# One parameter array, fewer warming products, and a split of the gate-column scaling between ScalarE and GpSimd in an attention and mixture-of-experts kernel

## Chip, core and metric

The kernel runs on one core of one Trainium2 chip. The metric is the device time of one execution in microseconds (us); the execution that was profiled has a span (first to last recorded instruction) that is a little shorter than its own time. The engines are TensorE (PE; its weight loads are PEld), VectorE (DVE), ScalarE (ACT), GpSimd (POOL) and SyncE (SP), which only issues transfers.

## Reference

All arrays are float32. A linear attention without softmax is followed by two top-1 expert layers over 2304 tokens of width 512.

```python
kv  = einsum('bhsd,bhse->bhde', k, v)            # 4 batches, 8 heads, 576 tokens, 64 wide
out = einsum('bhsd,bhde->bhse', q, kv)
rms = sqrt(mean(out*out, axis=-1) + 1e-6)
x   = out / rms * g_norm                         # then heads side by side: x is 2304 x 512

# layer 1: only tokens with x @ w_skip > 0; layer 2: all tokens, capacity 576 per expert
logits = x @ w_gate                              # 8 experts
e      = argmax(logits); gate_w = softmax(logits)[e]
y      = gate_w * (relu(x @ w1[e]) @ w2[e])      # 512 -> 1024 -> 512
# layer 1: x + y; layer 2: y
```

## The kernel before

The program is written engine by engine: each engine has its own instruction list in a fixed order, and counters (semaphores) that one engine raises and another waits for order the work between them. Nothing is reordered at run time, so an engine that waits holds back all that stands behind it in its list.

**Attention, first stage (keys and values).** For each of the 4 batches TensorE forms `k^T v` for the 4 pairs of heads (`keys_values`, line 1175, 80 instructions). ScalarE and VectorE copy the two halves of the result from PSUM into the tile `kvx` (`kv_low` line 627, `kv_high` line 811). TensorE turns it (`turn_kv`, line 1186), ScalarE copies the turned form (`kv_turned`, line 634, tile `kvt`), and TensorE multiplies it with `gw`, the gate matrix scaled by `g_norm` (`gate_columns`, line 1194). VectorE copies these 136 columns beside the others in `kvx` (line 817). `gw` is made by VectorE (line 806) from `gates` and `gcol`, once the six small transfers of parameters that ScalarE's queue issues (lines 617 to 623) have all landed: the semaphore `params` must reach 96. Batches 0 and 1 are done ahead of everything else; batches 2 and 3 are worked in between the output tiles, after tiles 2 and 5 (`MADE`), with their turning after 3 and 6 (`TURNED`) and their gate columns after 4 and 7 (`GATED`).

**Attention, second stage (18 output tiles of 128 tokens).** For tile `t` TensorE multiplies the queries with `kvx` into one of three PSUM buffers `o_ps[t % 3]` (`outputs`, line 1209), 128 output columns and 34 gate columns for each pair of heads. ScalarE squares the output columns (`squares`, line 640, tile `sq`), VectorE sums them by head (`sums`, line 821, tile `ms`), ScalarE takes the root (`roots`, line 645), and VectorE takes the reciprocal (line 826) and multiplies: the outputs into `xa` (`norm`, line 831, 128x512) and the gate columns into `glt` (line 834, 128x136). The second product raises `o_free`, for which TensorE waits before it writes that PSUM buffer again, three tiles later. GpSimd multiplies `xa` with `g_norm` (line 523, tile `g8`) and SyncE stores three tiles at a time. After every third tile VectorE sums the gate columns over the heads (`logit_sums`, line 842, tile `lg`). VectorE's list goes: sums of tile t, norm of tile t - 1, and after every third norm the logit sums.

TensorE issues products of two constant matrices that nobody reads (`keep_warm`, line 1161; one product is two instructions): 20 ahead of the first keys and values, 24 between the gate columns of batch 0 and the keys and values of batch 1, 3 after each output tile that has no other work behind it (tiles 0, 1 and 8 to 16), and 30 after the last.

**Routing and experts.** From the logits VectorE works out which token goes to which expert (`route`), TensorE builds the table of row numbers, GpSimd gathers the rows of the first experts from `x_dram`, and the expert products follow, about 460 us long, with the weights split into a high and a low part by ScalarE, VectorE and GpSimd.

SyncE's queue issues the large transfers at the start in this order: keys and values of batch 0 in two halves, of batch 1, queries of the first pair of batches in two pieces, keys and values of batches 2 and 3, queries of the second pair, and the first expert's `w1`.

Of the kernel before, what the change touches and what calls it, by code (L numbers as in the profile page):

```python
# [8 lines left out]
ALU = mybir.AluOpType  # L9
# [3 lines left out]
P = 128  # L13
# [3 lines left out]
BLOCK = 192  # L17


def build(nc, shape, q, k, v, g_norm, w_skip, w_gate, w1, w2, w_gate2, w1b, w2b, out):  # L20
# [13 lines left out]
    GH = 2 * E + 1  # L34
    GC = 2 * GH
# [3 lines left out]
    CHUNK = 3  # L39
# [92 lines left out]
    SM = HS + 4 * L1.n * 4  # L132
# [41 lines left out]
    KVW = P + GC  # L174
# [4 lines left out]
    glt = at("glt", 2 * KV, [P, NT, NH, GH])  # L179
# [4 lines left out]
    ATT = SM + PAIRS * KVW * 4  # L184
# [32 lines left out]
    gates = const("gates", [KC, GH])  # L217
    gw = const("gw", [PAIRS, GC])
    gcol = const("gcol", [1])
    eps = const("eps", [1])  # L220
    g8 = const("g8", [HD])
    none = const("none", [1], I32)


# [32 lines left out]
    with ctx:  # L257
        psum = ctx.enter_context(nc.psum_tensor("bank", [P, 8 * 512], F32))
        bank = [psum[:, n * 512:(n + 1) * 512] for n in range(8)]
        HID, SMALL, TR, Y = bank[0:3], bank[3], bank[4:6], bank[6:8]  # L260
        o_ps = [psum[:, n * 512:(n + 2) * 512].rearrange("p (m c) -> p m c", m=PAIRS) for n in (0, 2, 6)]
# [9 lines left out]
        def sem(name):  # L271
            return ctx.enter_context(nc.semaphore(name))
# [4 lines left out]
        consts, params = sem("consts"), sem("params")  # L277
# [4 lines left out]
        o_done, sq_done, summed, rooted, o_free = (sem(n) for n in ("o_done", "sq_done", "summed", "rooted", "o_free"))  # L282
        normed, scaled = sem("normed"), sem("scaled")
        x_out, spare_out = sem("x_out"), sem("spare_out")
        shifted, exped = sem("shifted"), sem("exped")
        counted, offs_done, hot_sb, spread_sb = sem("counted"), sem("offs_done"), sem("hot_sb"), sem("spread_sb")
# [99 lines left out]
        def _(sp):  # L386
            def load_kv(b, pairs, landed):
                for tile, t in ((kin[b], k), (vin[b], v)):
                    sp.dma_start(tile[:, pairs, :], t[b][:, pairs, :]).then_inc(landed, 16)
# [22 lines left out]
            def overflow_weights(L, e, m, n):  # L412
                sp.wait_ge(ov_out, (n + 1) * (16 * OT))
                sp.dma_start(ov_w1[:], L.w1[bass.ds(e, 1)].rearrange("a (c p) f -> p (a c) f", p=P)).then_inc(ov_w, 16)
                sp.dma_start(ov_w2[:], L.w2[bass.ds(e, 1)].rearrange("a (c p) d -> p (a c) d", p=P)).then_inc(ov_w, 16)

            load_kv(0, slice(0, PAIRS // 2), kv_first)
            load_kv(0, slice(PAIRS // 2, PAIRS), kv_in[0])
            load_kv(1, slice(0, PAIRS), kv_in[1])
# [60 lines left out]
        def _(pool):  # L480
            G = nc.gpsimd
# [34 lines left out]
                    out=x_dram, out_offset=bass.IndirectOffsetOnAxis(ap=none[:], axis=0),  # L516
                    in_=xa[:, NT - 1, :], in_offset=None, bounds_check=N - 1, oob_is_err=False).then_inc(ov_out, 16)

            pool.wait_ge(params, 16 * 6)
            for t in range(NT):  # L520
                pool.wait_ge(normed, t + 1)
                row = xa[:, t, 0:D].rearrange("p (h d) -> p h d", h=NH)
                G.tensor_tensor(row, row, g8[:].unsqueeze(1).to_broadcast([P, NH, HD]), ALU.mult).then_inc(scaled, 1)

            def split_w1(g):
                for c in range(KC // 2):
# [87 lines left out]
        @block.scalar  # L614
        def _(act):
            A = nc.scalar
            act.dma_start(gates[:, :, 0:E], w_gate.rearrange("(c p) e -> p c e", p=P)).then_inc(params, 16)
            act.dma_start(gates[:, :, E], w_skip.rearrange("(c p) -> p c", p=P),
                          allow_slow_non_contiguous=True).then_inc(params, 16)
            act.dma_start(gates[:, :, E + 1:GH], w_gate2.rearrange("(c p) e -> p c e", p=P)).then_inc(params, 16)  # L620
            for a in range(2):
                act.dma_start(gcol[a * HD:(a + 1) * HD, :], g_norm.rearrange("(d a) -> d a", a=1)).then_inc(params, 16)
            act.dma_start(g8[:], g_norm.rearrange("(a d) -> a d", a=1).to_broadcast([P, HD])).then_inc(params, 16)

            def kv_low(b):
                act.wait_ge(kv_done, b + 1)
# [9 lines left out]
            def squares(t):  # L636
                act.wait_ge(o_done, t + 1)
                if t >= 2:
                    act.wait_ge(summed, t - 1)
                A.activation(sq[t % 2][:].rearrange("p (m c) -> p m c", m=PAIRS), o_ps[t % 3][:, :, 0:P],  # L640
                             ACT.Square).then_inc(sq_done, 1)

            def roots(t):
                act.wait_ge(summed, t + 1)
                A.activation(rstd[:, t, :], ms[:, t, :], ACT.Sqrt, bias=eps[:], scale=1.0 / HD).then_inc(rooted, 1)
# [5 lines left out]
                kv_turned(b)  # L651
            for t in range(NT):
                squares(t)
                if t in MADE:
                    kv_low(MADE.index(t) + 2)
                if t in TURNED:
                    kv_turned(TURNED.index(t) + 2)
                roots(t)
# [123 lines left out]
        def _(dve):  # L782
# [16 lines left out]
            steps = Steps()  # L799


            dve.wait_ge(params, 16 * 6)
            dve.wait_ge(consts, 3)
            for a in range(2):
                half = slice(a * HD, (a + 1) * HD)
                V.tensor_scalar(gw[half, :, a * GH:(a + 1) * GH], gates[half, :, :], gcol[half, 0:1], None,
                                ALU.mult).then_inc(gw_sb, 1)

            def kv_high(b):
# [14 lines left out]
            def norm(t):  # L824
                dve.wait_ge(rooted, t + 1)
                steps.then(V.reciprocal(rstd[:, t, :], rstd[:, t, :]))
                inv = rstd[:, t, :].rearrange("p (m a) -> p m a", a=2).unsqueeze(3)
                if t == NT - 1:
                    dve.wait_ge(ov_out, 16 * OT)
                    dve.wait_ge(spare_out, 16)  # L830
                V.tensor_tensor(xa[:, t, 0:D].rearrange("p (m a d) -> p m a d", m=PAIRS, a=2),
                                o_ps[t % 3][:, :, 0:P].rearrange("p m (a d) -> p m a d", a=2),
                                inv.to_broadcast([P, PAIRS, 2, HD]), ALU.mult).then_inc(normed, 1)
                V.tensor_tensor(
                    glt[:, t, :, :].rearrange("p (m a) c -> p m a c", a=2),
                    o_ps[t % 3][:, :, P:KVW].rearrange("p m (a c) -> p m a c", a=2),
                    inv.to_broadcast([P, PAIRS, 2, GH]), ALU.mult).then_inc(o_free, 1)

            def logit_sums(n):
                tiles = slice(n * CHUNK, (n + 1) * CHUNK)  # L840
                dve.wait_ge(o_free, (n + 1) * CHUNK)
                last = V.tensor_reduce(lg[:, tiles, 0:GH], glt[:, tiles, :, :].rearrange("p t h c -> p t c h"), AX.X,
                                       ALU.add)
                if n == NCH - 1:
                    steps.then(last)
# [310 lines left out]
        def _(pe):  # L1156
            T = nc.tensor

            def keep_warm(ps, products):
                for _ in range(products):  # L1160
                    T.matmul(ps[:, 0:P], ident[:], ones[:], start=True, stop=True)  # L1161
# [36 lines left out]
            def outputs(t):  # L1198
                u, j = divmod(t, J)
                if j == 0:  # L1200
                    pe.wait_ge(mg_sb, 2 * (u + 1))
                    pe.wait_ge(q_in[u][0], 16)
                elif j == FIRST:
                    pe.wait_ge(q_in[u][1], 16)
                if t >= 3:
                    pe.wait_ge(o_free, t - 2)
                for m in range(PAIRS):
                    for a in range(2):
                        last = T.matmul(o_ps[t % 3][a * HALF:(a + 1) * HALF, m, 0:KVW], qin[u][:, j, m, a * HALF:(a + 1) * HALF],  # L1209
                                        kvx[2 * u + a][:, m, :], start=True, stop=True)  # L1210
                last.then_inc(o_done, 1)
# [5 lines left out]
            keys_values(0, high_pairs)  # L1217
            turn_kv(0)
            gate_columns(0)
            keep_warm(bank[5], 24)  # L1220
            keys_values(1, range(PAIRS))
            turn_kv(1)
            gate_columns(1)
            for t in range(NT):
                outputs(t)
                for b in range(2, NB):
                    if t == MADE[b - 2]:
                        keys_values(b, range(PAIRS))
                    if t == TURNED[b - 2]:
                        turn_kv(b)  # L1230
                    if t == GATED[b - 2]:
                        gate_columns(b)
                if t not in (*MADE, *TURNED, *GATED) and t + 1 < NT:
                    keep_warm(bank[4], 3)
            keep_warm(bank[4], 30)

            def offsets(L):
# [231 lines left out]
            overflow.run(L2, overflow_products, overflow.ask(L2))  # L1469


_INS = ["q", "k", "v", "g_norm", "moe_w_skip", "moe_w_gate", "moe_w1", "moe_w2", "moe2_w_gate", "moe2_w1", "moe2_w2"]


# [25 lines left out]
```

## Time and profile before

| what | value |
|---|---|
| median of three runs | 576.02 us (574.98 to 576.98) |
| the profiled execution, its own time | 573.11 us |
| its span | 571.4 us |
| TensorE busy | 535.0 us, 94% of the span |
| VectorE, ScalarE, GpSimd busy | 59%, 47%, 29% |
| mean granted TensorE clock | 0.954 of full |
| share of TensorE in the chain that ended last | 83% |

A granted clock of 1.00 is 2.4 GHz and 0.50 is 1.2 GHz. Start times are in us from the start of the span. An engine can be busy with work that nobody waits for, the warming products above all, so a share of busy time says little here by itself. The chain that ended last is followed back from the last instruction, at each step to what released it.

### The profile page before, as it was taken

The numbers are of one execution on the slowest core, as the hardware profiler recorded it, in microseconds if no ns is written. First come the engines' busy times: TensorE is split into PE (matmuls) and PEld (weight loads), VectorE is DVE, ScalarE is ACT, GpSimd is POOL, SyncE is SP. The second block draws the span as 40 slices with busy tenths as digits, with TensorE's granted clock in tenths as the row PEclk, the third lists the DMA queues.
The fourth block names the chain that finished last, engine by engine and source line by source line (L and its number), as shares of the span: only waits on it lengthen the run. The fifth ranks groups of instructions, "written<-read, shape, count | busy, mean of one in ns | idle before, by whom it ended". The sixth has DMA issues, their size and how long they took to land.

```text
span 571.4 us, 9689 instructions
## 1 busy us (share of the span) xinstructions
PE 535.0 (94%) x3686; PEld 480.3 (84%) x3687; DVE 335.0 (59%) x760; ACT 268.4 (47%) x597; POOL 165.2 (29%) x165
## 2 busy tenths in 40 slices
PE   6199999999999999999989999999999999999993
PEld 6188888899999999999877979899897979898882
DVE  0003889878688788788685565535362645546430
ACT  1002445186576577577530364535352555545420
POOL 6001463413624633643503023040221303031101
PEclk9678999899999999999978799999999999999997
DMA  8990453399558576761022976463636355511000
GB/s 305 417 417 8 141 237 116 92 387 340 177 221 292 181 254 243 249 234 51 20 27 53 376 286 205 166 230 136 211 80 248 101 175 200 170 40 42 13 20 16
DMA packets 42515, 102.47 MB, mean 179 GB/s; under 512 B 11579, under 2 KB 11579, under 8 KB 41440
## 3 DMA queue, kind: packets, MB, share of 16 engines
q1 hardware_dynamic: 34976, 86.24, 42.3%
q0 software_dynamic: 5600, 15.48, 8.3%
q8 instruction: 33, 0.54, 0.4%
q10 hardware_dynamic: 1888, 0.07, 0.2%
q14 instruction: 18, 0.15, 0.1%
HBM read 89.77 MB, written 13.59 MB: 181 GB/s over the span
## 4 chain that ended last, share of the span: by engine, by line
PE 83%; DMA 6%; DVE 5%; issue 2%; ACT 1%; POOL 1%; ACTq 1%; POOLq 0%; DVEq 0%
PE bank L1286 10%; PE bank L1304 7%; PE bank L1352 6%; PE bank L1354 6%; PE bank L1353 6%; PE bank L1290 6%; PE bank L1291 6%; PE bank L1292 6%; PE bank L1267 5%; PE bank L1288 4%; DMA g<-in_g_norm 4%; PE bank L1209 3%; PE bank L1321 3%; PE bank L1306 3%; PE bank L1161 3%; DMA rows<-x_dram,rows_of 3%
## 5 line engine op out<-in xcount | busy, mean ns | idle before, releaser
L1045 DVE TENSOR_TENSOR w2l<-w2raw,w2h 128x512 fp32r<-128x512 f32 x128 | 88.3, 690 | 31.1 <-ACT w2h L677 29.5
L1286 PE MATMUL bank<-xt,w1h 128*128 128x384 f32 (+5 forms) x320 | 91.7, 365 | 0.0
L1288 PE MATMUL bank<-xt,w1l 128*128 128x192 f32 (+5 forms) x320 | 79.6, 249 | 0.0
L677 ACT CAST w2h<-w2raw 128x512 fp32r<-128x512 f32 x128 | 78.2, 613 | 0.0
L559 POOL DMA_INDIRECT out_rows<-yrow,rows_of x23 | 24.5, 1066 | 178.2 <-ACT yrow L740 178.2
L1290 PE MATMUL bank<-xt,w1h 128*128 128x384 f32 (+6 forms) x224 | 69.3, 309 | 1.3 <-issue 1.3
L1304 PE MATMUL bank<-hx,w2h 128*128 128x384 f32 (+5 forms) x256 | 69.3, 353 | 0.1
L1291 PE MATMUL bank<-xt,w1h 128*128 128x384 f32 (+6 forms) x224 | 69.2, 309 | 0.0
L1292 PE MATMUL bank<-xt,w1l 128*128 128x384 f32 (+6 forms) x224 | 69.1, 308 | 0.0
L663 ACT CAST w1h<-w1raw 128x1024 fp32r<-128x1024 f32 x64 | 64.8, 1053 | 0.0
L1288 PEld LDWEIGHTS bank<-xt,w1l 128*128 128x128 f32 x320 | 63.6, 199 | 0.0
L528 POOL TENSOR_TENSOR w1l<-w1raw,w1h 128x1024 fp32r<-128x1024 f32 x16 | 38.9, 2452 | 83.9 <-ACT w1h L663 83.9
L1286 PEld LDWEIGHTS bank<-xt,w1h 128*128 128x128 f32 x320 | 62.7, 196 | 0.2
L1029 DVE TENSOR_TENSOR w1l<-w1raw,w1h 128x1024 fp32r<-128x1024 f32 x48 | 58.1, 1240 | 7.4 <-ACT w1h L663 7.4
L1306 PE MATMUL bank<-hx,w2l 128*128 128x192 f32 (+5 forms) x256 | 61.5, 240 | 0.0
L1352 PE MATMUL bank<-w2h,hx 128*128 128x512 f32 (+2 forms) x144 | 58.1, 403 | 0.0
L551 POOL DMA_INDIRECT rows<-x_dram,rows_of x39 | 44.9, 1150 | 44.2 <-DVE rows_of L935 33.0
L1354 PE MATMUL bank<-w2h,hx 128*128 128x512 f32 (+2 forms) x144 | 56.8, 394 | 0.0
L1353 PE MATMUL bank<-w2l,hx 128*128 128x512 f32 (+2 forms) x144 | 56.8, 394 | 0.0
L1306 PEld LDWEIGHTS bank<-hx,w2l 128*128 128x128 f32 x256 | 48.9, 191 | 0.0
L1161 PE MATMUL bank<-ones,ident 128*128 128x128 f32 x306 | 45.2, 311 | 3.7 <-POOL ident L486 3.7
L1304 PEld LDWEIGHTS bank<-hx,w2h 128*128 128x128 f32 x256 | 48.1, 188 | 0.4 <-DVE yt L1071 0.3
(174 smaller groups left out, 934.0 us busy)
## 6 DMA issues: line engine op xcount, KB each, us to landing
w1raw<-in_moe_w SPq DMA_DIRECT2D x16, 2048.0 KB, 9.3
w2raw<-in_moe_w SPq DMA_DIRECT2D x16, 2048.0 KB, 9.9
x_dram<-xa SPq DMA_DIRECT2D x6, 792.0 KB, 4.0
kin<-in_k SPq DMA_DIRECT2D x3, 1152.0 KB, 19.5
vin<-in_v SPq DMA_DIRECT2D x3, 1152.0 KB, 21.7
qin<-in_q SPq DMA_DIRECT2D x2, 1536.0 KB, 24.1
qin<-in_q SPq DMA_DIRECT2D x2, 768.0 KB, 20.9
kin<-in_k SPq DMA_DIRECT2D x2, 576.0 KB, 5.6
```

The lines of the kernel that those rows point to most:

```text
L677: A.copy(w2h[:, f, :], w2raw[g % 2][:, f, :]).then_inc(w2_hi, 1)
L1045: V.tensor_tensor(w2l[:, f, :], w2raw[g % 2][:, f, :], w2h[:, f, :].bitcast(F32), ALU.subtract)\
L1286: T.matmul(hidden[:, 0:2 * n].rearrange("p (s n) -> p s n", s=2), w1h[:, c, cols], xt[:, :, c, 0:n], start=(c == 0), stop=False)
L1288: last = T.matmul(ps, w1l[:, c, cols], xth[:, c, 0:n], start=False, stop=(c == KC - 1))
L1290: T.matmul(ps, w1h[:, c, cols], xth[:, c, 0:n], start=(c == 0), stop=False)
L1291: T.matmul(ps, w1h[:, c, cols], xtl[:, c, 0:n], start=False, stop=False)
L1292: last = T.matmul(ps, w1l[:, c, cols], xth[:, c, 0:n], start=False, stop=(c == KC - 1))
L1304: T.matmul(Y[d % 2][:, 0:2 * n].rearrange("p (s n) -> p s n", s=2), w2h[:, f, cols], ht[:, :, f, 0:n], start=(f == 0), stop=False)
L1306: last = T.matmul(Y[d % 2][:, 0:n], w2l[:, f, cols], hth[:, f, 0:n], start=False, stop=(f == FC - 1))
L1352: T.matmul(Y[r % 2][0:n, :], high, w2h[:, f, :], start=(f == 0), stop=False)
L1353: T.matmul(Y[r % 2][0:n, :], high, w2l[:, f, :], start=False, stop=False)
L1354: last = T.matmul(Y[r % 2][0:n, :], low, w2h[:, f, :], start=False, stop=(f == FC - 1))
```

## The change

Four things are done:

- On the host the two gate matrices, `w_skip` and `g_norm` are laid out as one array `by_row` of 128 rows of 133 float32, and SyncE loads it into one tile `given` with one transfer that stands ahead of all others on its queue. The six transfers on ScalarE's queue are gone. `gates`, `gcol` and `g8` are now parts of `given`.
- The 24 warming products ahead of batch 1's keys and values are gone, and the 3 after an output tile become 1.
- ScalarE copies the 136 gate columns of a tile, unscaled, from PSUM to one of two buffers `graw` (`gate_sums`, behind `squares`). GpSimd multiplies them with the reciprocal root into `glt`, ahead of its product with `g_norm`. VectorE's product of line 834 is gone.
- TensorE waits for `normed` and `graw_sb` in place of `o_free`; the logit sums wait for GpSimd's `glt_sb`.

```diff
+            sp.dma_start(given[:], by_row[:, :]).then_inc(params, 16)
             load_kv(0, slice(0, PAIRS // 2), kv_first)
...
-            pool.wait_ge(params, 16 * 6)
+            pool.wait_ge(params, 16)
             for t in range(NT):
                 pool.wait_ge(normed, t + 1)
+                pool.wait_ge(graw_sb, t + 1)
+                inv = rstd[:, t, :].rearrange("p (m a) -> p m a", a=2).unsqueeze(3)
+                G.tensor_tensor(glt[:, t, :, :].rearrange("p (m a) c -> p m a c", a=2),
+                                graw[t % 2][:].rearrange("p m (a c) -> p m a c", a=2),
+                                inv.to_broadcast([P, PAIRS, 2, GH]), ALU.mult).then_inc(glt_sb, 1)
                 row = xa[:, t, 0:D].rearrange("p (h d) -> p h d", h=NH)
...
-            act.dma_start(gates[:, :, 0:E], w_gate.rearrange("(c p) e -> p c e", p=P)).then_inc(params, 16)
-            act.dma_start(gates[:, :, E], w_skip.rearrange("(c p) -> p c", p=P),
-                          allow_slow_non_contiguous=True).then_inc(params, 16)
-            act.dma_start(gates[:, :, E + 1:GH], w_gate2.rearrange("(c p) e -> p c e", p=P)).then_inc(params, 16)
-            for a in range(2):
-                act.dma_start(gcol[a * HD:(a + 1) * HD, :], g_norm.rearrange("(d a) -> d a", a=1)).then_inc(params, 16)
-            act.dma_start(g8[:], g_norm.rearrange("(a d) -> a d", a=1).to_broadcast([P, HD])).then_inc(params, 16)
...
+            def gate_sums(t):
+                if t >= 2:
+                    act.wait_ge(glt_sb, t - 1)
+                A.copy(graw[t % 2][:], o_ps[t % 3][:, :, P:KVW]).then_inc(graw_sb, 1)
...
                 squares(t)
+                gate_sums(t)
...
-                V.tensor_tensor(
-                    glt[:, t, :, :].rearrange("p (m a) c -> p m a c", a=2),
-                    o_ps[t % 3][:, :, P:KVW].rearrange("p m (a c) -> p m a c", a=2),
-                    inv.to_broadcast([P, PAIRS, 2, GH]), ALU.mult).then_inc(o_free, 1)
 
             def logit_sums(n):
-                dve.wait_ge(o_free, (n + 1) * CHUNK)
+                dve.wait_ge(glt_sb, (n + 1) * CHUNK)
...
                 if t >= 3:
-                    pe.wait_ge(o_free, t - 2)
+                    pe.wait_ge(normed, t - 2)
+                    pe.wait_ge(graw_sb, t - 2)
...
             gate_columns(0)
-            keep_warm(bank[5], 24)
             keys_values(1, range(PAIRS))
...
                 if t not in (*MADE, *TURNED, *GATED) and t + 1 < NT:
-                    keep_warm(bank[4], 3)
+                    keep_warm(bank[4], 1)
```

## Rows read from the trace of the kernel before

**Rows 1.** Chain that ended last, 0 to 50 us: start us, us, what.

```profile
4.01 20.30 DMA g<-in_g_norm
...
24.91 0.44 DVE kvx L811
25.40 1.13 PE bank L1186 x4
26.55 0.59 ACT kvt L634
27.19 1.92 PE bank L1194 x8
29.11 8.09 PE bank L1161 x48
37.20 3.53 PE bank L1175 x80
...
41.24 0.67 PE bank L1186 x4
...
44.04 1.75 PE bank L1209 x16
45.79 1.58 PE bank L1161 x6
...
49.05 0.87 PE bank L1161 x6
49.91 1.25 PE bank L1209 x16
```

**Rows 2.** Timeline, keys and values of batch 0: start us, us, engine, line, operation.

```profile
10.06 3.58 PE L1175 MATMUL bank<-vin,kin 128*64 128x64 f32 x80
```

**Rows 3.** SyncE's issues at 0.90, 4.16 and 6.76 us: KB, us to landing.

```profile
kin<-in_k SPq DMA_DIRECT2D x1, 576.0 KB, 4.1
...
vin<-in_v SPq DMA_DIRECT2D x1, 1152.0 KB, 13.3
...
vin<-in_v SPq DMA_DIRECT2D x1, 1152.0 KB, 21.7
```

**Rows 4.** Stretches: busy us of each engine, granted clock (PEclk), DMA share, GB/s.

```profile
17.50:24.30 6.80, 0.00 (x0) 0.00 (x0) 0.00 (x0) 0.00 (x0) 0.00 (x0) 0.50 1.01 423
...
41.50:44.90 3.40, 2.33 (x24) 1.98 (x24) 0.30 (x1) 0.59 (x1) 0.00 (x0) 0.98 0.45 175
...
69.77:86.78 17.01, 17.01 (x177) 14.21 (x177) 15.31 (x35) 7.18 (x16) 10.57 (x9) 1.00 0.58 231
```

**Rows 5.** Timeline of VectorE and GpSimd over the output tiles.

```profile
66.94 0.85 DVE L842 TENSOR_REDUCE lg<-glt 128x51 f32<-128x408 f32 x1
...
79.00 0.69 DVE L831 TENSOR_TENSOR xa<-bank,rstd 128x512 f32<-128x512 f32 x1
...
79.77 1.28 POOL L523 TENSOR_TENSOR xa<-xa,g 128x512 f32<-128x512 f32 x1 [0.87 <-DVE xa L831]
79.93 0.85 DVE L842 TENSOR_REDUCE lg<-glt 128x51 f32<-128x408 f32 x1
...
81.52 0.69 DVE L831 TENSOR_TENSOR xa<-bank,rstd 128x512 f32<-128x512 f32 x1
...
83.25 0.69 DVE L831 TENSOR_TENSOR xa<-bank,rstd 128x512 f32<-128x512 f32 x1
...
86.30 0.85 DVE L842 TENSOR_REDUCE lg<-glt 128x51 f32<-128x408 f32 x1
...
91.58 0.87 DVE L842 TENSOR_REDUCE lg<-glt 128x51 f32<-128x408 f32 x1
```

**Rows 6.** Groups by line and shape: busy us, mean ns of one, idle before.

```profile
L834 DVE TENSOR_TENSOR glt<-bank,rstd 128x136 f32<-128x136 f32 x18 | 5.2, 289 | 0.0
...
L571 POOL COPY turn<-ident 128x512 f32<-128x512 f32 x1 | 1.6, 1601 | 0.0
L572 POOL COPY turn<-gates 128x32 f32<-128x32 f32 x1 | 0.2, 203 | 0.0
```

More of the change, by code:

```diff
@@ L17, with build @@
 BLOCK = 192
-def build(nc, shape, q, k, v, g_norm, w_skip, w_gate, w1, w2, w_gate2, w1b, w2b, out):
+def build(nc, shape, q, k, v, by_row, w1, w2, w1b, w2b, out):
     NB, NH, SEQ, HD = shape
@@ L183, in build @@
     assert KV + 3 * D * 4 <= SM - R1
-    ATT = SM + PAIRS * KVW * 4
+    graw = [at(f"graw{u}", SM + (PAIRS * KVW + u * PAIRS * GC) * 4, [P, PAIRS, GC]) for u in range(2)]
+    ATT = SM + (PAIRS * KVW + 2 * PAIRS * GC) * 4
     ms = at("ms", ATT, [P, NT, NH])
@@ L216, in build @@
     blocks = const("blocks", [max(L1.region, L2.region) // BLOCK])
-    gates = const("gates", [KC, GH])
+    given = const("given", [KC * GH + 1 + HD])
+    gates = given[:, 0:KC * GH].rearrange("p (c g) -> p c g", c=KC)
+    gcol, g8 = given[:, KC * GH:KC * GH + 1], given[:, KC * GH + 1:KC * GH + 1 + HD]
     gw = const("gw", [PAIRS, GC])
-    gcol = const("gcol", [1])
     eps = const("eps", [1])
-    g8 = const("g8", [HD])
     none = const("none", [1], I32)
@@ L281, in build @@
         mg_done, mg_sb, gw_sb = sem("mg_done"), sem("mg_sb"), sem("gw_sb")
-        o_done, sq_done, summed, rooted, o_free = (sem(n) for n in ("o_done", "sq_done", "summed", "rooted", "o_free"))
+        o_done, sq_done, summed, rooted = (sem(n) for n in ("o_done", "sq_done", "summed", "rooted"))
         normed, scaled = sem("normed"), sem("scaled")
+        graw_sb, glt_sb = sem("graw_sb"), sem("glt_sb")
         x_out, spare_out = sem("x_out"), sem("spare_out")
@@ L517, in _ @@
                     in_=xa[:, NT - 1, :], in_offset=None, bounds_check=N - 1, oob_is_err=False).then_inc(ov_out, 16)
-            pool.wait_ge(params, 16 * 6)
+            pool.wait_ge(params, 16)
             for t in range(NT):
                 pool.wait_ge(normed, t + 1)
+                pool.wait_ge(graw_sb, t + 1)
[3 more added lines that the diff above has]
+                                inv.to_broadcast([P, PAIRS, 2, GH]), ALU.mult).then_inc(glt_sb, 1)
                 row = xa[:, t, 0:D].rearrange("p (h d) -> p h d", h=NH)
-                G.tensor_tensor(row, row, g8[:].unsqueeze(1).to_broadcast([P, NH, HD]), ALU.mult).then_inc(scaled, 1)
+                G.tensor_tensor(row, row, g8.unsqueeze(1).to_broadcast([P, NH, HD]), ALU.mult).then_inc(scaled, 1)
             def split_w1(g):
@@ L799, in _ @@
             steps = Steps()
-            dve.wait_ge(params, 16 * 6)
+            dve.wait_ge(params, 16)
             dve.wait_ge(consts, 3)
@@ L805, in _ @@
                 half = slice(a * HD, (a + 1) * HD)
-                V.tensor_scalar(gw[half, :, a * GH:(a + 1) * GH], gates[half, :, :], gcol[half, 0:1], None,
+                V.tensor_scalar(gw[half, :, a * GH:(a + 1) * GH], gates[half, :, :], gcol[half, :], None,
                                 ALU.mult).then_inc(gw_sb, 1)
@@ L1469, in _ @@
             overflow.run(L2, overflow_products, overflow.ask(L2))
-_INS = ["q", "k", "v", "g_norm", "moe_w_skip", "moe_w_gate", "moe_w1", "moe_w2", "moe2_w_gate", "moe2_w1", "moe2_w2"]
+_INS = ["q", "k", "v", "by_row", "moe_w1", "moe_w2", "moe2_w1", "moe2_w2"]
 def kernel(**inputs):
@@ L1484 @@
     by_pair = dict(inputs)
+    gates = np.concatenate([inputs["moe_w_gate"], inputs["moe_w_skip"][:, None], inputs["moe2_w_gate"]], axis=1)
+    gains = inputs["g_norm"]
+    by_pair["by_row"] = np.concatenate([gates.reshape(-1, P, gates.shape[1]).transpose(1, 0, 2).reshape(P, -1),
+                                        np.tile(gains, P // d)[:, None], np.tile(gains, (P, 1))], axis=1)
     by_pair["q"] = inputs["q"].reshape(b // 2, 2, h // 2, 2, half, s // half, d).transpose(0, 3, 6, 5, 2, 1, 4)\
```

## The prediction

> **What bounds the kernel now.** I read the chain that ended last first, over the attention stage that the change touches. From 4.01 to 24.31 us it is one transfer, the broadcast of `g_norm` into `g8`, the sixth of ScalarE's small ones [rows 1]. Keys and values of batch 0 had been finished at 13.64 us (10.06 + 3.58) [rows 2], so TensorE stands idle for over ten microseconds, because VectorE's first instruction waits for `params` and the copy `kvx` stands behind it. Then comes batch 0's turning and gate product, then 8.09 us of warming products that stand ahead of batch 1's keys and values on TensorE though nobody reads them. The first output tile starts at 44.04 us [rows 1].
>
> The stretches say what the idle time does to the clock: 0.50 granted from 17.5 to 24.3 us, after TensorE had stopped at 13.64. They also show TensorE busy for all 17.01 us of the output tiles from 69.77 on, at 1.00, with VectorE busy for 15.31 of them [rows 4]. That busy share is in good part warming products: 0.87 of them against 1.25 us of real work in a tile [rows 1]. So in the output stage TensorE's list and VectorE's list run at nearly the same pace, 6.37 us for three tiles (86.30 - 79.93) [rows 5]. From the last logit sums (91.58) on the order is fixed: routing, gather, experts. I found nothing there that holds on to an absolute time. The transfers of SyncE's first list are all in long before the routing starts. So what the last logit sums gain, the end gains.
>
> **Part 1: parameters in one transfer, 24 products gone.** The new transfer has 128 rows of 532 bytes, 68 KB, first on the queue. The nearest price is the first keys' 576 KB at 4.1 us from issue [rows 3]; 68 KB cannot need more in the same place, and nobody asks for them before 13.64. Ends: nothing on the path if it lands by then, the old 20.3 us if a transfer of parameters is as slow in any place. I take nothing. Its issue moves SyncE's other issues later by some 0.45 us, and six transfers of small pieces leave; for the landing of batch 1's values these roughly cancel, and I keep 17.5 us (4.16 + 13.3) [rows 3]. The start of batch 0's products is held by the 20 warming products until 10.06, so the half microsecond is hidden there.
>
> The new order of events, with the full-clock durations of [rows 1] while the clock is still up: copy `kvx` 13.64 + 0.44 and handover, 14.1; turning 0.67, 14.8; copy `kvt` 0.59, 15.4; gate product 1.1 (its 1.92 at half clock over the 1.7 that the turning shows), 16.6. TensorE is free at 16.6 and waits for batch 1's values until 17.5. What was hidden behind the parameters is then the next limit, but only 0.9 us of it. Keys and values of batch 1 take 3.53 us at full clock. From 13.64 to 17.5 TensorE has done little, as in 41.5 to 44.9, where it was busy for 2.33 of 3.40 us and after which its next products ran at the lower level (outputs 1.75 against 1.25 us, six warming instructions 1.58 against 0.87) [rows 1, 4]. So I expect part of these 80 instructions at 1.2 GHz. The trace has none at that level. Bounds: nothing more, or twice the time, 3.5 us more. The turning rises by a factor of 1.7 (1.13 against 0.67), and the level rose again within some microseconds of dense work (0.66 mean over the 8.09 us); I take 1.2 us more. So 17.5 + 3.53 + 1.2 = 22.25. From there to the first output tile it was 44.04 - 40.73 = 3.31 us [rows 1]. The first output tile starts at 25.55 us: **18.5 us earlier**.
>
> Data for what follows: batch 2's values land at 28.5 us (6.76 + 21.7) [rows 3] and are asked for after three tiles, near 31. That is the tightest; batch 3 and the last queries, next in the same queue, have more than 5 us to spare.
>
> **Part 2: the output stage.** Up to the second logit sums (44.04 to 66.94 = 22.90 us) [rows 1, 5] TensorE's real work for batches 2 and 3 leads. Only the products behind tiles 0 and 1 go: two thirds of 1.58 and of 0.87, 1.63 us [rows 1]. The outputs of the first tiles I leave at the price they had.
>
> VectorE loses 0.29 us a tile [rows 6] and could use it only if nothing else takes its place. GpSimd now has two products a tile. The long one is 1.27 us [rows 5]. The short one has 136 elements and is not in the trace. Bounds: in proportion to the long one, 0.34 us; along the line through the two copies (203 ns at 32, 1601 at 512) [rows 6], 0.51. The line from the short copy to the long product gives 0.44; I take 0.45. So 1.72 us a tile on GpSimd, and the norms, which followed each other at 1.73 us (83.25 - 81.52) [rows 5], would now follow at about 1.4 to 1.6. GpSimd falls behind inside a group of three, and VectorE's logit sums wait for the third short product. Group by group: GpSimd starts 0.08 us after a norm (79.69 to 79.77), does short, long, short, long, short, and 0.06 later the logit sums start; from their start to the end of the next norm it is 82.21 - 79.93 = 2.28 us [rows 5]. One group is 0.08 + 3 x 0.45 + 2 x 1.27 + 0.06 + 2.28 = **6.31 us** against 6.37. The relief is given back as a wait. GpSimd's slack hid it before; for VectorE the wait is new, and sums of the next tile and the next norm, for which TensorE and SyncE wait, are queued behind it.
>
> After the last norm it costs more. The last two norms follow each other closely, and the interval between the last two logit sums was only 5.28 us (91.58 - 86.30) [rows 5]; by the same count it becomes 6.31.
>
> Sum from the first output tile to the last logit sums: 22.90 - 1.63 + 0.59 (first waits: 0.08 + 0.45 + 0.06) = 21.86; the next interval 6.31 + 0.21 for a copy of gate columns; three of 6.31. That is 47.3 us, against 91.58 - 44.04 = 47.54 [rows 1, 5]: 0.2 us gained. With 0.34 and 0.51 for the short product the 15 or so of them on the path give 1.6 us less and 0.9 more.
>
> ScalarE's copy of 136 columns costs less than the 0.59 us of 512 columns [rows 1] and runs while VectorE sums the squares just made, 0.69 us; if that cover went, it would be at most 0.3 us a tile. Its wait for GpSimd is two tiles back. The store of the last three tiles follows the last long product, which ended 1.27 us after the logit sums began before and does so still.
>
> The page GPSIMD Engine Reference of the Trainium skill, section 3.1 Elementwise, prices such a product at about 2.6 cycles an element; as an estimate 136 elements would be 0.29 us plus dispatch, and the group then 5.9 us or a little more. The long product's 1.27 us is more than that rule's 1.11 for 512, so the row is the safer guide.
>
> **Sum.** 18.5 + 0.2 = 18.7 us; I take off 0.2 for a clock that may be a little lower somewhere. The profiled execution's 573.11 us becomes 554.6. That execution was 2.9 us faster than the median of the runs; against 576.02 the forecast is **557.5 us**.
>
> **Rivals.**
> 1. *The clock stays low through the output stage.* For: TensorE would be busy for 3 x (1.25 + 0.29) = 4.6 of 6.3 us, 74%, where it had been busy throughout at 1.00; in 41.5 to 44.9 it was busy for 69% and the level fell [rows 4]. Against: those were short products with gaps. Price if it holds for the whole stage: 16 outputs at 0.5 (8 us) less the slack of the late tiles (10 x 0.4), two more keys and values (2.4) and twice turning and gates (2.5), 9 us: 566.5. If it holds only in late tiles, a tile is 1.75 + 0.53 = 2.28 on TensorE, 6.8 a group against 6.3, 2 us in all: 559.5. By the page TensorE: Matmul & The Clock Gate, "What's actually happening", the lower level is the default and activity releases it; it speaks against taking warming products away, and by it this rival would be the forecast.
> 2. *VectorE's relief is kept.* If GpSimd kept up, 18 x 0.29 = 5.2 us more: 552.3. Against: the count above; even with no backlog the third short product has to be awaited. A middle case, short product 0.34 us and no loss in batch 1's products, gives 1.6 + 1.2: 554.7.
> 3. *The parameters are late all the same*, so the change does not do what it says: landing 20.3 us after issue, at 21.2, the chain of batch 0 and 1 starts there. 0.3 + 0.26 + 0.44 + 1.13 + 0.65 + 1.95 + 3.6 + 3.3 later, at 32.9, come the outputs, 11.1 us earlier than before: 565.
> 4. *Slower: GpSimd becomes the bound.* If a product that broadcasts along its innermost axis runs far worse than the long one, the stage is GpSimd's. With g us for it the last logit sums come near 25.55 + 6.6 + 3g + 5 x (4.96 + 3g); that passes 91.58 at g = 1.9. With 2.1 us it would be 579 us. Against: that is over the price of a product nearly four times as long [rows 5].
>
> **How the numbers follow.** Forecast (555.5 to 559.5) 0.58; clock 0.20, mostly 559.5 to 562; relief kept, wholly or in the middle case, 0.14; parameters or batch 2's data late 0.05; slower 0.03. The range 554 to 562 leaves out about 0.07 below and 0.11 above. Within 0.3% (1.7 us, what a measurement of this kernel can tell from no change) only a cancelling of 18 us would fall: 0.01. Faster 0.96, slower 0.03.
>
> **What would show it.** First output tile at about 25.5 us and no transfer in the chain before it but batch 1's values; 80 instructions of batch 1 longer than 3.53 us at a granted clock under 1; logit sums of VectorE waiting for GpSimd six times; groups of three at 6.3 us; short products near 0.45 us. Wrong if the clock stays at 0.50 beyond the first tiles, if the short product is far from 0.45, or if the gather does not move up with the last logit sums.

## The result and the profile after

The changed kernel took 549.1 us (median of four runs, 546.5 to 551.95) against 575.75 for the kernel before on the same chip: ratio 0.9536, 95% interval 0.947 to 0.9602, faster by 26.7 us. In two further rounds, each beside the kernel before, it was 553.3 (ratio 0.9601, 0.9555 to 0.9647) and 550.5 (0.9547, 0.9508 to 0.9587). All 16 runs have a median of 551.5 us; 40 runs of the kernel before, in the four later rounds, one of 574.75. Medians below are of all runs of a kernel, while ratios and intervals leave out one run each of p3_one and p7_late that lay more than 1.5% above the fastest of its kernel (without them their medians are 544.8 and 547.25 us). The profiled execution took 551.95 us, the slowest of its four.

The page of the profile after, its span and the granted clock in 40 slices: TensorE's idle stretch from 13.64 to 25.40 us [rows 1, 2] is gone, and with it the low clock of slices 2 to 4, which the kernel before granted at 0.6 to 0.8.

```profile
span 550.2 us, 9548 instructions
...
PEclk9999997999999999999977999999999999999998
```

The chain that ended last (start us, us, what). It answers to [rows 1]: no parameter transfer and no 8 us of products. Batch 1's 80 instructions follow batch 0's gate product directly, at full clock, and the first output tile starts at 24.58 us and not at 44.04. The last line is new in the chain: 22 warming products (44 instructions) ahead of the first gathered rows took 7.89 us, mostly at half clock, and became the limit there. In p3_one the transfer of these rows stands there instead, and the stretch from the last logit sums to the first expert product takes 20.7 us.

```profile
16.66 1.08 PE bank L1198 x8
17.74 3.53 PE bank L1179 x80
...
24.58 1.35 PE bank L1214 x16
...
82.11 7.89 PE bank L1165 x44
```

The two transfers, KB and us from issue to landing, answer to [rows 3]: the parameters need 1.8 us, and batch 1's values (issued at 4.19) land at 15.7 us, not at 17.5. That time differs between executions: in 12 of the 15 profiles with the one array this transfer needs 11.4 to 11.7 us, in p5_open12 12.2, and in p1_params and p3_fill 13.2 and 13.5, as in the kernel before.

```profile
given<-in_by_row SPq DMA_DIRECT2D x1, 66.5 KB, 1.8
...
vin<-in_v SPq DMA_DIRECT2D x1, 1152.0 KB, 11.5
```

And the same transfer in p1_params:

```profile
vin<-in_v SPq DMA_DIRECT2D x1, 1152.0 KB, 13.2
```

One group of three tiles in the timeline, beside [rows 5]. VectorE's logit sums wait 0.53 us for GpSimd's short product and 1.12 us the last time. GpSimd itself is not behind there: it had been idle for 1.33 and 0.60 us before two of these short products. From one logit sums to the next it is 6.41 and 6.39 us, then 5.78.

```profile
52.11 0.84 DVE L846 TENSOR_REDUCE lg<-glt 128x51 f32<-128x408 f32 x1 [0.53 <-POOL glt L528]
...
53.69 0.69 DVE L839 TENSOR_TENSOR xa<-bank,rstd 128x512 f32<-128x512 f32 x1
...
54.45 0.42 POOL L528 TENSOR_TENSOR glt<-graw,rstd 128x136 f32<-128x136 f32 x1 [1.33 <-DVE xa L839]
54.48 1.32 PE L1214 MATMUL bank<-kvx,qin 128*64 128x162 f32 x16 [1.10 <-issue]
54.83 1.09 POOL L532 TENSOR_TENSOR xa<-xa,given 128x512 f32<-128x512 f32 x1
...
58.07 0.42 POOL L528 TENSOR_TENSOR glt<-graw,rstd 128x136 f32<-128x136 f32 x1 [0.60 <-DVE xa L839]
...
58.52 0.86 DVE L846 TENSOR_REDUCE lg<-glt 128x51 f32<-128x408 f32 x1 [0.53 <-POOL glt L528]
...
64.91 0.86 DVE L846 TENSOR_REDUCE lg<-glt 128x51 f32<-128x408 f32 x1 [0.53 <-POOL glt L528]
...
70.69 0.87 DVE L846 TENSOR_REDUCE lg<-glt 128x51 f32<-128x408 f32 x1 [1.12 <-POOL glt L528]
```

The way from one logit sums to the next can be added up from the same timeline: logit sums, sums and norm on VectorE 2.27 us (52.11 to 54.38), 0.10 until TensorE, which had waited for that norm, begins the next output tile, 1.32 for the tile, 0.67 for its squares on ScalarE, 1.52 for sums and norm, 0.53 for the short product. That is 6.41 us, with no long product in it.

Stretches (busy us of each engine, granted clock, DMA share, GB/s), beside [rows 4]: full clock to the end of the output tiles, half clock for most of 82 to 90 us.

```profile
17.00:24.00 7.00, 5.79 (x99) 4.90 (x98) 0.73 (x2) 0.95 (x2) 0.00 (x0) 1.00 1.00 424
...
48.00:70.70 22.70, 20.00 (x204) 16.68 (x205) 17.68 (x36) 11.66 (x30) 16.42 (x24) 1.00 0.52 206
...
82.00:90.00 8.00, 8.00 (x46) 7.88 (x46) 7.40 (x20) 0.00 (x0) 5.11 (x5) 0.62 0.29 78
```

Where the 21.2 us between the two profiled spans (571.4 and 550.2) came from:

| part | before | after | difference |
|---|---|---|---|
| start to first output tile | 44.04 | 24.58 | -19.46 |
| first output tile to last logit sums | 47.54 | 46.11 | -1.43 |
| last logit sums to first expert product | 20.73 | 21.56 | +0.83 |
| first expert product to the end | 459.1 | 458.0 | -1.15 |

### The profile page after: what moved, and what is told of

Read it like the earlier page. It is cut to its first block, busy times and chain, and to the rows that moved or that the text cites. A ratio compares the mean times of both kernels' runs of the same rounds, so it can differ in the third digit from the quotient of the medians.

```text
span 550.2 us, 9548 instructions
## 1 busy us (share of the span) xinstructions
PE 520.2 (95%) x3594; PEld 465.8 (85%) x3595; DVE 332.6 (60%) x742; ACT 271.9 (49%) x615; POOL 167.9 (31%) x183
## 4 chain that ended last, share of the span: by engine, by line
PE 81%; POOL 6%; issue 5%; DVE 4%; DMA 2%; ACT 1%; POOLq 0%; DVEq 0%
PE bank L1290 10%; PE bank L1308 7%; PE bank L1356 6%; PE bank L1358 6%; PE bank L1357 6%; PE bank L1294 6%; PE bank L1295 6%; PE bank L1296 6%; PE bank L1271 5%; PE bank L1292 4%; PE bank L1325 3%; POOL xa L532 3%; PE bank L1310 3%; PE bank L1165 3%; DMA rows<-x_dram,rows_of 2%
## 5 line engine op out<-in xcount | busy, mean ns | idle before, releaser
L1290 PE MATMUL bank<-xt,w1h 128*128 128x384 f32 (+5 forms) x320 | 89.9, 360 | 0.0
L1043 DVE SCALAR_TENSOR_TENSOR hx<-bank,hx 128x256 fp32r<-128x256 f32 (+3 forms) x88 | 29.5, 366 | 28.9 <-ACT hx L690 28.7
## 6 DMA issues: line engine op xcount, KB each, us to landing
qin<-in_q SPq DMA_DIRECT2D x2, 768.0 KB, 20.6
```

What stands on the lines that cost most here:

```text
L1290: T.matmul(hidden[:, 0:2 * n].rearrange("p (s n) -> p s n", s=2), w1h[:, c, cols], xt[:, :, c, 0:n], start=(c == 0), stop=False)
```

## The experiments

Two quantities are used below. Half-clock time of an execution is worked out from its mean granted clock: 2 x (1 - clock) x span. The stage of the output tiles is read from the first output tile's start to the start of the last logit sums.

### The parts, one after another

**p1_params**: the change with 24 and 3 warming products and VectorE's scaling put back, so only the one parameter array is left.

```diff
+            keep_warm(bank[5], 24)
...
-                    keep_warm(bank[4], 1)
+                    keep_warm(bank[4], 3)
```

and GpSimd's short product and ScalarE's copy replaced by the old product of line 834.

> The kernel before with the one parameter array alone (24 and 3 warming products, VectorE scales the gate columns). Forecast's steps: the parameters land early and the 24 products still stand ahead of batch 1, so batch 0's gate product ends at 16.6 to 17.7 us, the products take about 7 us at full clock, the first output tile starts near 31 us, 13 us earlier than before: ratio near 0.977. Rival (the clock carries much of the gain): the idle stretch goes and with it some 17 us at half clock of which 1 to 4 us are on the path, and later stretches stay as they are; then also near 0.977, but with the first output tile at 31 us and a granted clock of 0.98. GpSimd's long product: if its fall from 1.27 to 1.09 us comes from the place of its factors in the new tile, it is 1.09 here; if from the short product ahead of it, 1.27.

**p2_no24**: p1_params without the 24 products.

> As p1_params, and without the 24 warming products. Forecast: the first output tile at 25.5 us, with batch 1's keys and values partly at half clock (1.2 us more). The profile after suggests 24.6 us and full clock. Ratio to before: 0.966 to 0.968 if only the path counts; lower if the runs lose fewer half-clock stretches later on.

**p3_one**: p2_no24 with 1 product after a tile and not 3. It is the whole change but the split of the gate columns.

> As p2_no24, with 1 warming product after a tile in place of 3, VectorE still scaling the gate columns. Forecast: TensorE no longer sets the pace, VectorE's own 5.97 us for three tiles does, so this kernel is up to 2 us faster than p2_no24 and not slower than the whole change. Rival (VectorE's relief pays): the whole change is faster than this one by 2 us or more. If fewer products let the clock fall, the stage gets longer than in p2_no24 and its granted clock goes under 1.

**p4_split3**: the whole change, but with 3 products after a tile.

> As the changed kernel, with 3 warming products after a tile as before. Forecast: TensorE at 2.12 us a tile and GpSimd's chain at 6.3 to 6.4 us a group are level, so 1 to 2 us slower than the changed kernel (tiles 0 and 1 and the handovers), and no faster than p2_no24: the split alone buys nothing. Rival: the split alone is worth 3 us or more against p2_no24.

All four ran on one chip, beside the kernel before at 574.5 us:

| kernel | median us | ratio (95%) | first tile | output stage |
|---|---|---|---|---|
| p1_params | 555.7 | 0.967 (0.963 to 0.972) | 29.55 | 48.29 |
| p2_no24 | 548.9 | 0.954 (0.949 to 0.958) | 25.36 | 48.17 |
| p3_one | 545.1 | 0.947 (0.943 to 0.951) | 23.85 | 44.90 |
| p4_split3 | 554.4 | 0.963 (0.958 to 0.967) | 24.92 | 49.92 |

The array alone brings 18.8 us, where its path is 14.5 us shorter (44.04 - 29.55). The 24 products bring 6.8, the products after a tile 3.8, though there the intervals of the two ratios overlap. The split costs: 5.4 us from p2_no24 to p4_split3, of which the output stage shows 1.75 and the expert stage below 5.3. The direction of all four was as the forecast's mechanism has it, the sizes of the medians were not.

The 3.8 us can't be put down to the products alone: the output stage of p3_one is 3.3 us shorter than that of p2_no24, but 3.1 of these lie ahead of its first logit sums (11.73 against 14.82 us), where the first tiles of p2_no24 ran at half clock (2.43 us for the first, against 1.32 in p3_one). Among the late tiles two products fewer changed a group of three from 6.40 and 6.37 us to 6.38 and 6.29. With one product TensorE waits for VectorE between late tiles (0.36 and 0.86 us in p3_one), so there the products that were taken away became waits.

The rows of p4_split3 (TensorE, start us, us) also give the price that was missing before: 80 instructions of batch 1 with half clock in them, 4.97 against 3.58 us for those of batch 0, and an output tile at half clock, 2.43 us.

```profile
16.62 4.97 PE L1179 MATMUL bank<-vin,kin 128*64 128x64 f32 x80
...
24.92 2.43 PE L1214 MATMUL bank<-kvx,qin 128*64 128x162 f32 x16 [0.39 <-DVE kvx L825]
```

And GpSimd's long product is already short in p1_params, with no short product ahead of it (busy us, mean ns of one, idle before):

```profile
L527 POOL TENSOR_TENSOR xa<-xa,given 128x512 f32<-128x512 f32 x18 | 19.6, 1092 | 48.4 <-DVE xa L833 48.4
```

### The spread of times

**after_again**: the changed kernel unaltered.

> The changed kernel once more, unaltered, for more pairs of time and granted clock. The theory formed after the result: its executions differ by stretches of about 3.4 us at 1.2 GHz, so span minus half of the time at half clock is the same, 535 to 536 us, in all of them, and the times spread over some 5 us. Rival: the spread has another cause (transfers, GpSimd); then span minus half of the half-clock time spreads as the times do.

553.3 us, six runs from 548.2 to 554.4. Their granted clock goes from 0.983 to 0.963, half-clock time from 18.6 to 40.9 us. Span minus half of it lies between 532.3 and 537.2: a spread of 4.9 us against 6.2 in the times, and not the constant that I expected. A likely reason is that half-clock time in which nothing waits for TensorE costs nothing; no run separates it. Over the 16 runs of the changed kernel time and half-clock time go together with a slope of 0.32 and a correlation of 0.94. That is a correlation over three rounds of runs, not an experiment on the clock.

The expert stage, which no kernel here changes, shows it without the path: from the first expert product to the end it took 453.6 to 460.0 us over the 16 profiled executions, with 13 to 28 us of half-clock time in it (summed over stretches of 1 us). The slope is 0.43 us for each us, the correlation 0.87:

| profile | expert stage | half-clock us in it |
|---|---|---|
| before | 459.1 | 28.3 |
| p4_split3 | 460.0 | 25.9 |
| p7_late | 459.5 | 25.4 |
| changed | 458.0 | 21.9 |
| after_again | 455.5 | 18.6 |
| p2_no24 | 454.7 | 17.0 |
| p3_one | 453.6 | 16.2 |
| p1_params | 454.5 | 13.2 |

The table, with the other profiles, holds more. In the eight profiles with the one array and the split this stage took 455.5 to 460.0 us, 458.0 on average, with 18 to 26 us of half-clock time; in the seven with the array and without the split it took 453.6 to 456.3, 454.8 on average, with 13 to 19. No kernel changes a line of it. The difference lies mostly in half-clock stretches in the middle of the stage, some 180 to 240 us behind the first expert product. Since the kernel before has no split and 459.1 us, the split alone can't be what causes them.

### Fewer warming products still

**p5_open12**: p3_one with `keep_warm(bank[4], 12)` in place of 20 at the start.

> p3_one with 12 in place of 20 opening products. Theory: keys and values of batch 0 then start near 8.5 us and not at 10.1 to 11.2, batch 0's gate product ends near 15, and batch 1 starts when its values land, near 15.7: 1 to 1.5 us faster than p3_one (545.1). Rival: the level falls during the first stage, as less is done, and costs 1 to 2 us back in batch 1 or in the first tiles.

551.4 us (0.958, 0.954 to 0.962), the rival's side and more than its price: 5 to 6 us slower than p3_one in its two rounds on other chips (545.1 and 546.2; ratios 0.947 and 0.950). All six runs lay between 550.6 and 552.8 us, with granted clocks of 0.963 to 0.969. Of the 5.8 us between the two profiled spans (548.8 and 543.0), 2.8 lie ahead of the first output tile (26.64 against 23.85) and 1.9 in the output stage. TensorE waited 1.86 us for batch 1's values, and then everything to the second tile ran at half clock:

```profile
16.48 5.53 PE L1177 MATMUL bank<-vin,kin 128*64 128x64 f32 x80 [1.86 <-DMA vin<-in_v]
...
24.33 1.92 PE L1196 MATMUL bank<-gw,kvt 128*128 128x34 f32 x8 [0.68 <-ACT kvt L631]
```

**p6_none**: p3_one with no product after a tile (`pass` in place of `keep_warm(bank[4], 1)`).

> p3_one with no warming product after a tile. If the clock rival of the forecast holds anywhere, it is here: TensorE is busy for 12 of some 18 us of the late tiles, granted clock under 1 there, and a tile at 2.4 us on TensorE: 2 to 4 us slower than p3_one. Theory without it: the same as p3_one within 1 us, since VectorE sets the pace.

548.6 us (0.952, 0.946 to 0.958), 2.4 to 3.5 us above p3_one's two rounds where the same within 1 us was expected; by the intervals it is not clearly slower. The clock stayed at full in the late tiles with TensorE busy for 15.63 of 21.5 us, 73% (stretch, columns as above). Its output stage, 46.1 us, was 1.2 us longer than p3_one's, all of it ahead of the second logit sums, where the clock was low at the start (0.72 from 24 to 35 us). The late groups kept their 6.38 and 6.31 us.

```profile
50.00:71.50 21.50, 15.63 (x179) 13.04 (x178) 19.55 (x47) 9.10 (x20) 11.71 (x12) 1.00 0.54 218
```

### The wait for GpSimd

**p7_late**: the changed kernel with logit sums one tile later.

```diff
-                if t >= 1 and t % CHUNK == 0:
+                if t > 1 and t % CHUNK == 1:
                     logit_sums(t // CHUNK - 1)
```

> The changed kernel with the logit sums of a group of three asked for one tile later on VectorE, so that they no longer wait for GpSimd (all but the last). Forecast's mechanism: a group then falls from 6.4 to 5.2 to 5.6 us, and only the last logit sums still wait: 2 to 3 us faster than the changed kernel on the same chip, with intervals between logit sums under 5.8 us. Rival (ScalarE's or GpSimd's own chain sets the group): no change, groups stay at 6.4.

548.0 us (0.950, 0.944 to 0.955), beside after_again at 553.3. That is more than was expected, and more than the same edit brought between p9_fill_late and p10_fill below. The logit sums (VectorE's timeline) wait for GpSimd only once, a group takes 5.75 us (67.28 - 61.53) and not 6.4, and the last interval 4.23. The profile of p9_fill_late has the same intervals, 5.75 to 5.78 and 4.23:

```profile
61.53 0.83 DVE L846 TENSOR_REDUCE lg<-glt 128x51 f32<-128x408 f32 x1
67.28 0.85 DVE L846 TENSOR_REDUCE lg<-glt 128x51 f32<-128x408 f32 x1
71.51 0.87 DVE L846 TENSOR_REDUCE lg<-glt 128x51 f32<-128x408 f32 x1 [1.11 <-POOL glt L528]
```

So the wait is what takes VectorE's relief back, and ScalarE's chain does not set the group at 6.4 us.

**p8_pad**: the changed kernel with three unused columns ahead of `g8` in the parameter tile.

```diff
-    given = const("given", [KC * GH + 1 + HD])
+    given = const("given", [KC * GH + 4 + HD])
```

> The changed kernel with g8 three columns further on in the parameter tile (column 72, byte 288, and not column 69, byte 276). In every kernel with the new tile GpSimd's long product took 1.09 us, with or without a short product ahead of it, where the kernel before has 1.27. If it is the place of g8 in memory, it goes back towards 1.27 us here and the groups of three lengthen from 6.4 by up to 0.4 us (two long products stand in the chain of a group, where GpSimd is behind). If it is anything else of the new tile, it stays at 1.09.

One execution, 555.8 us, read for its profile and not for its time. The kernel gives each of these tiles a multiple of 32 bytes, and 133 and 136 columns both take 544, so no other tile moves. The long product is back at its old price, the short one unchanged at 415 ns (groups by line: busy us, mean ns):

```profile
L532 POOL TENSOR_TENSOR xa<-xa,given 128x512 f32<-128x512 f32 x18 | 22.9, 1275 | 0.0
```

But the groups did not lengthen: logit sums at 55.13, 61.55 and 67.95 us, 6.42 and 6.40 apart. Only the last interval rose, from 5.8 to 6.00, with a wait of 1.35 us. Even at 1.27 us the long product is not in the chain of a group, except the last, where the norms follow each other closely and GpSimd does fall behind.

### Products in TensorE's waits

Seven single products stand between the steps of batches 0 and 1:

```diff
+            keep_warm(bank[7], 1)
             turn_kv(0)
+            keep_warm(bank[7], 2)
             gate_columns(0)
             keys_values(1, range(PAIRS))
+            keep_warm(bank[4], 1)
             turn_kv(1)
+            keep_warm(bank[4], 2)
             gate_columns(1)
+            keep_warm(bank[4], 1)
```

**p9_fill_late**: p7_late with them.

> p7_late with seven single warming products in the gaps in which TensorE waits for ScalarE and VectorE between the keys and values, the turning and the gate products of batches 0 and 1. Theory: they lie in waits of 0.4 to 0.7 us and cost nothing, and the level no longer falls between 17 and 32 us, where up to 10 us at half clock cost up to 4.5 us (p7_late: first second-logit sums at 50.0 us, the changed kernel 45 to 46): median 543 to 545, with first output tile at 24.2 to 24.9 us and full clock to 70 us. Rival: the gaps are too few to matter and some executions still have the low stretch; then the median stays at 548.

**p10_fill**: the changed kernel with them.

> The changed kernel with the same seven products and nothing else. Theory: the first stage is the same in every execution, the spread of times comes only from later stretches, and the median is some 2 us under that of the changed kernel (549 to 553 in two rounds of runs). Against p9_fill_late it is 3 to 4 us slower, the price of the logit sums' wait for GpSimd.

549.6 us (0.955, 0.950 to 0.960) and 550.9 (0.956, 0.952 to 0.961). Neither expectation held: p9_fill_late was to come at 543 to 545, p10_fill some 2 us under the changed kernel and 3 to 4 above p9_fill_late. The output stage of p9_fill_late was the shortest of all, 43.74 us, and its last logit sums came at 67.26 us, 3.1 before those of p10_fill. Of that 1.3 us arrived in the median. In the profiles p9_fill_late's expert stage took 460.0 us against 458.0.

### The split, on one chip, and the products again

**after_third**: the changed kernel.

> The changed kernel a third time, beside p3_again on one chip. Two rounds of runs gave 549.1 and 553.3 us and ratios of 0.954 and 0.960. Theory: 549 to 553 again, span minus half of the half-clock time 535 to 537.

**p3_again**: p3_one.

> p3_one unaltered: all of the change but the split of the gate columns. Theory: its last logit sums come 1.2 us sooner after the first tile than in the changed kernel (44.9 against 46.1), so it is 1 to 3 us faster than after_third on the same chip. Rival: the 4 to 8 us by which it was faster than the changed kernel's runs came from the draw of half-clock stretches alone; then the two medians are within 1 us.

**p3_fill**: p3_one with the seven products.

> p3_one with the seven products in TensorE's waits of the first stage. Theory: no half-clock stretch before 70 us in any execution, first tile at 23.5 to 24.3 us; median like p3_again or up to 1.5 us faster. Rival: the stretches only move to a later place; same median, same mean clock.

550.5 us (0.9547, 0.9508 to 0.9587), 546.2 (0.9501, 0.9454 to 0.9548) and 545.5 (0.9469, 0.9433 to 0.9505). The two kernels without the split are 4 to 5 us faster than the changed kernel on one chip, where 1 to 3 were expected; the intervals of after_third and p3_again overlap a little, those of after_third and p3_fill do not. Span minus half of the half-clock time was to be 535 to 537 us in after_third and lay between 533.2 and 539.3. Over both rounds p3_one's ten runs have a median of 545.8 us against 551.5 for the 16 of the changed kernel, with 22.5 and 27.4 us of mean half-clock time. It is the better version, with or without the seven products. Of its 5.7 us the output stage accounts for 1.2 (44.90 against 46.11) and the expert stage for some 3 (on average 454.0 against 456.7 in their own profiles); where the rest lies the profiles don't show. That the seven products keep the clock up is refuted: in p3_fill's profile the level fell all the same, during batch 1's keys and values (stretch), after a wait of 0.87 us for their values (landed at 17.8), and the first tile came at 26.14 us.

```profile
18.00:22.00 4.00, 4.00 (x64) 3.35 (x66) 0.00 (x0) 0.00 (x0) 0.00 (x0) 0.57 1.00 426
```

## Why the prediction missed

The forecast was 557.5 us, the median 549.1, 8.4 lower. The miss adds up: first tile at 24.58 and not 25.55 (1.0 us); output stage 46.11 and not 47.3 (1.2); the rest of the profiled execution 0.5; and 5.75 from how profiled executions stand to medians. Of the output stage's 1.2 us, 1.1 lie ahead of the second logit sums (20.74 us and not 21.86): the forecast left the first outputs "at the price they had", which for the first two was partly half clock (1.75 and 1.74 us), and they took 1.33. Behind it the groups cost 0.45 more than forecast and the last interval 0.5 less.

**The step that failed most: "That execution was 2.9 us faster than the median of the runs; against 576.02 the forecast is 557.5".** The 2.9 us were carried over as if they belonged to the kernel. The changed kernel's profiled execution was 2.85 us slower than its median. In the changed kernel the time of an execution goes with its half-clock stretches, as the 16 runs and the expert stages show, and the sum had no term for them outside the attention stage. For the 2.9 us of the kernel before this is no explanation: its profiled execution was the faster one, although its granted clock, 0.954, is at the low end of the 0.952 to 0.967 of its 40 runs. What made it fast stays open. The 40 runs of the kernel before had 46.8 us of half-clock time on average, the 16 of the changed kernel 27.4. Some of the difference was idle time that costs nothing by itself. With all runs pooled the gain is 23.2 us where 18.5 was forecast, so about 3.5 us of the miss was the first round's luck. The pooled 551.5 us would still lie below the range of 554 to 562.

**Parameters at nothing on the path:** right. They landed 1.8 us after issue, and alone they moved the first tile by 14.5 us, though the 24 products were still there.

**Batch 1 waits for its values until 17.5 us:** not in the profiled execution. They landed at 15.7, before TensorE asked for them at 17.7. In p3_fill they landed at 17.8 and TensorE did wait, and in p1_params, with the one array too, the transfer took 13.2 us. So the earlier landing can't be put down to the six small transfers being gone; the time differs between executions. It hardly mattered here, because in this execution the 20 opening products ended at 11.2 us and not at 10.06.

**1.2 us for half clock in batch 1:** not paid in the profiled execution (3.53 us), but about the right price where it falls: 1.4 us in p4_split3 and p3_fill, 1.95 in p5_open12. It was a chance and not a term.

**VectorE's relief is given back as a wait:** right, and stronger than said. The wait was seen six times, 0.53 us and at the end 1.12; taking it away in p7_late shortened a group from 6.4 to 5.75 us; and the output stage without the split is 1.2 us shorter. A group was forecast at 6.31 us and was 6.40. **The reason given, GpSimd falling behind, was wrong for the groups:** it was idle before short products, and in p8_pad a long product of 1.275 us changed no group. The forecast's count of 6.31 us, with two long products in it, came near by luck. What closes the loop is the way added up beside [rows 5] above, through VectorE, TensorE and ScalarE, with the short product's 0.42 us and its handovers as the only part of GpSimd in it. Only at the end, where the wait rose to 1.12 us, was GpSimd behind. That last interval, forecast at 6.31, was 5.78.

**Prices:** short product 0.417 against 0.45 us. The long one 1.09 us against 1.27, which I had taken unchanged from [rows 5]; p8_pad shows that the place of `g8` in its tile makes the difference. The page GPSIMD Engine Reference of the Trainium skill, section 3.1 Elementwise, gives about 2.6 cycles an element, as an estimate 1.11 us for 512: the new place meets it, the old one took 15% more.

**The clock stays low through the output stage (rival 1):** it did not; 1.00 from 48 to 70.7 us. Even with no product after a tile, TensorE at 73% busy kept full clock (p6_none). The page TensorE: Matmul & The Clock Gate of the Trainium skill, "What's actually happening", has activity release the lower level. Here real products did that in the late tiles, while in the first stage, with its gaps, warming products did matter: eight fewer at the start cost 5 to 6 us. Twenty did not keep the level in every execution either: it fell in batch 1's products of p4_split3 and p3_fill. **Slower (rival 4)** was far off, the short product being 0.42 and not 1.9 us.

**"What the last logit sums gain, the end gains":** nearly. They came 20.9 us earlier and the span shrank by 21.2, but only because 0.83 us lost to warming products at half clock and 1.15 us gained in the expert stage nearly cancel. The stretch that lost 0.83 us took 20.6 to 23.5 us over the profiled executions. No run takes the 22 warming products in it away.

Open: why the changed kernel has more half-clock time than p3_one (27.4 against 22.5 us). The profiles put most of it in the middle of the expert stage; no run explains it.

## What to carry to other kernels

Look for a small transfer at the head of a chain before anything else: 18.8 us, of a whole gain of 22 to 27, came from loading 67 KB of parameters in one piece and first. Work moved off a busy engine is no gain when that engine must soon wait for the result; delay the consumer, which shortened the output stage by 2.4 us here and the median by 1.3 and 5.3, or leave the work where it is. Where a kernel's executions differ in granted clock, forecast from several runs and not from one profiled execution, and price half-clock stretches as a chance.

## What the runs showed of the hardware

- GpSimd's product of 128x512 took 1.275 us with its factors at byte 288 of the parameter tile and 1.09 us at byte 276, in otherwise equal kernels.
- The six small parameter transfers, 1888 packets on ScalarE's queue, needed up to 20.3 us; one transfer of 66.5 KB at the head of SyncE's queue needed 1.8.
- The same 1152 KB transfer at the same place in the queue took 11.4 to 13.5 us over 15 profiled executions.
- The 16 executions of the changed kernel, in three rounds, lie between 546.5 and 554.4 us with granted clocks of 0.985 to 0.963.
